# Moving the sums of four from POOL to DVE, and the mean of squares and the weight splits to later places

## The edit

`kd`, `qd` and `vd` are now all made on DVE: keys and queries as four `reduce_sum` a group (two heads each, innermost stride one), values as three `tensor_tensor` additions over 72 partitions where two `reduce_sum` over 128 and 16 partitions stood. The 144 pooled positions are laid out as 72 + 72 in place of 128 + 16, in `vd`, `vquad`, `pdT`, and the transposes and output matmuls that read them. The mean of squares moves from unit 38 to unit 41, its squares and sums by one unit, and the 12 steps of the root are pressed into units 42 to 50. The first three high splits behind the attention on ACT, and the two low ones on POOL, move behind the first two sigmoids and the last four additions of outputs. The loads, waits and counts that follow from this (`ks_done` counts four a group, `vd_done` three) are left out below, as is the 72 + 72 form of transposes, `take_turned` and `values`.

```diff
@@ -30,7 +30,7 @@
 GC = NH * D
 NG = 4
 ND = 4
-HK = (128, SD - 128)
+HK = SD // 2
 NQ = 3
 QD = SD // NQ
 SDP = (NQ - 1) * QD + 64
@@ -64,18 +64,16 @@
 SPLIT_AT = (21, 24, 27, 30, 35, 38)
-SQUARES_AT = (33, 34, 36)
-SUM_SQ_AT = (35, 36, 38)
-MEAN_SQ_AT = 38
-ROOT_AT = tuple(range(39, 51))
-NORM_AT = (51, G_ALL)
-SPLIT_X_AT = (G_ALL, G_ALL)
-
-
-SUM_FOUR_AT = (1, 2, 3, 4, 7, 8)
-FIRST_SUM_FOUR_AT = (3, 4, 5, 6, 7, 8)
-SUM_V_AT = (10, 12)
-ADD_DOWN_AT = (5, 6, 11, 12)
+SQUARES_AT = (34, 35, 37)
+SUM_SQ_AT = (36, 37, 39)
+MEAN_SQ_AT = 41
+ROOT_AT = (42, 43, 44, 45, 46, 47, 48, 48, 49, 49, 50, 50)
+
+
+SUM_FOUR_AT = (1, 3, 5, 7)
+FIRST_SUM_FOUR_AT = (4, 5, 6, 7)
+SUM_V_AT = (10, 11, 12)
+ADD_DOWN_AT = (5, 7, 11, 12)
 ADD_DOWN_OF = (0, 2, 1, 3)
@@ -307,11 +305,12 @@
                         sp.dma_start(dst[QB:QB + HALO, x, NL - 1, :], v[S - HALO:S, :]).then_inc(done, 16)
             def load_vquad(b):
-                ready(sp, vd_done, 2 * b)
+                ready(sp, vd_done, 3 * b)
                 for x in range(2):
-                    v = v_d[batch0(b) + x][:, D * head0(b):D * head0(b) + GC].rearrange("(p r) n -> p r n", r=FACTOR)
-                    sp.dma_start(vquad[0][:, x, :, :], v[0:HK[0], :, :]).then_inc(vq_in, 16)
-                    sp.dma_start(vquad[1][:, x, :, :], v[HK[0]:SD, :, :]).then_inc(vq_in, 16)
+                    for kt in range(2):
+                        v = v_d[batch0(b) + x][S // 2 * kt:S // 2 * kt + S // 2, D * head0(b):D * head0(b) + GC]
+                        sp.dma_start(vquad[:, kt, x, :, :],
+                                     v.rearrange("(p r) n -> p r n", r=FACTOR)).then_inc(vq_in, 16)
             def rows_of(src, b, t0, t1):
                 return src[batch0(b):batch0(b) + 2, :, head0(b):head0(b) + NH, t0:t1].rearrange("b d h s -> (b d) h s")
@@ -404,30 +403,6 @@
                 nc.gpsimd.tensor_tensor(w, w, sums_of(g)[:, :, None].broadcast_to(shape_of(g)),
                                         ALU.mult).then_inc(nrm_done, 1)
-            def sum_four(b, n):
-
-
-                if n == 0:
-                    pool.wait_ge(k_in[b], 16)
-                    if b == 0:
-                        pool.wait_ge(k_part[0], 16)
-                        pool.wait_ge(k_part[1], 16)
-                    ready(pool, qk_done, NU * b)
-                if n == 3:
-                    pool.wait_ge(q_in[b], 16)
-                    if b == 0:
-                        pool.wait_ge(q_part[0], 16)
-                        pool.wait_ge(q_part[1], 16)
-                ready(pool, ks_done, 6 * b + n)
-                if n < 3:
-                    src, dst = kp[b % 2][:, :, HALO:HALO + S], kd[:, :, :]
-                else:
-                    src, dst = qs[b % 2][:, :, :], qd[:, :, 0:SD]
-                src = src.rearrange("p a (s r) -> p a s r", r=FACTOR)
-                r = n % 3
-                nc.gpsimd.tensor_tensor(dst, dst if r else src[:, :, :, 0], src[:, :, :, r + 1],
-                                        ALU.add).then_inc(ks_done, 1)
-
             def add_down(b, x):
                 if x == 0:
@@ -448,19 +423,14 @@
                 b, i = group_of(g), g % NU
                 if g > 0:
                     normalise(g - 1)
-                sum_at = FIRST_SUM_FOUR_AT if b == 0 else SUM_FOUR_AT
-                if i in sum_at:
-                    sum_four(b, sum_at.index(i))
                 if i in ADD_DOWN_AT and b > 0:
                     add_down(b - 1, ADD_DOWN_AT.index(i))
                 if g in SPLIT_AT:
                     split_low(SPLIT_AT.index(g))
             normalise(G_ALL - 1)
-            split_low(PA)
-            split_low(PA + 1)
             for x in range(ND):
                 add_down(NG - 1, x)
-            for n in range(PA + 2, NRAW):
+            for n in range(PA, NRAW):
                 split_low(n)
         @block.scalar
@@ -583,9 +553,6 @@
                 for m in range(KT):
                     nc.scalar.copy(xT[:, m, bass.ds(c * C1, C1)], ACC[m][:, 0:C1]).then_inc(y_done, 1)
-            for n in range(PA, PA + 3):
-                split_high(n)
-
             def chunk(c, par, first=False, last=False, c0=False):
                 for j in range(J1):
                     t, tp = J1 * c + j, j % 2
@@ -598,7 +565,7 @@
                     if not (last and j == J1 - 1):
                         sigmoid(t + 1, (tp + 1) % 2)
                     if c0 and PA + 3 * j + 3 < NPIECE1:
-                        for n in range(PA + 3 * j + 3, PA + 3 * j + 6):
+                        for n in range(PA + (3 * j + 3 if j else 0), PA + 3 * j + 6):
                             split_high(n)
                     if last and j > 0:
                         for n in range(3 * j - 3, min(3 * j, NPIECE2)):
@@ -717,12 +684,36 @@
                 dve.wait_ge(sum_done, g + 1)
                 nc.vector.reciprocal(sums_of(g), sums_of(g)).then_inc(rcp_done, 1)
-            def sum_values(b, half):
-
-                dve.wait_ge(vq_in, 64 * (b + 1))
-                ready(dve, pv_done, NU * b)
-                nc.vector.reduce_sum(vd[half][:, :, :], vquad[half][:, :, :, :].rearrange("p b r n -> p b n r"),
-                                     AX).then_inc(vd_done, 1)
+            def sum_four(b, n):
+
+
+
+                if n == 0:
+                    dve.wait_ge(k_in[b], 16)
+                    dve.wait_ge(q_in[b], 16)
+                    if b == 0:
+                        dve.wait_ge(k_part[0], 16)
+                        dve.wait_ge(k_part[1], 16)
+                        dve.wait_ge(q_part[0], 16)
+                        dve.wait_ge(q_part[1], 16)
+                    ready(dve, qk_done, NU * b)
+                h = slice(n // 2 * 2, n // 2 * 2 + 2)
+                if n % 2 == 0:
+                    src, dst = kp[b % 2][:, h, HALO:HALO + S], kd[:, h, :]
+                else:
+                    src, dst = qs[b % 2][:, h, :], qd[:, h, 0:SD]
+                nc.vector.reduce_sum(dst, src.rearrange("p a (s r) -> p a s r", r=FACTOR), AX).then_inc(ks_done, 1)
+
+            def sum_values(b, n):
+
+                if n == 0:
+                    dve.wait_ge(vq_in, 64 * (b + 1))
+                    ready(dve, pv_done, NU * b)
+                else:
+                    dve.wait_ge(vd_done, 3 * b + n)
+                first = vd[:, :, :, :] if n else vquad[:, :, :, 0, :]
+                nc.vector.tensor_tensor(vd[:, :, :, :], first, vquad[:, :, :, n + 1, :],
+                                        ALU.add).then_inc(vd_done, 1)
             def sum_squares(c, ks):
@@ -782,12 +773,16 @@
                     subtract(g)
                 if g > 0:
                     sums(g - 1)
+                sum_at = FIRST_SUM_FOUR_AT if b == 0 else SUM_FOUR_AT
+                if i in sum_at:
+                    sum_four(b, sum_at.index(i))
                 if i in SUM_V_AT:
                     sum_values(b, SUM_V_AT.index(i))
                 if g in SUM_SQ_AT:
                     sum_squares(0, (SUM_SQ_AT.index(g),))
-                if g in ROOT_AT:
-                    root_step(0, ROOT_AT.index(g))
+                for n in range(12):
+                    if ROOT_AT[n] == g:
+                        root_step(0, n)
             sums(G_ALL - 1)
             dve.wait_ge(misc_in, 16)
             for half in range(2):
...
```

More of the change, by code:

```diff
@@ L117, in fused_kernel @@
         vwin[0] = sb("vwin0", [KW, 2, NL, GC], stack=att)
-        vquad = [sb("vquad0", [HK[0], 2, FACTOR, GC], stack=att), sb("vquad1", [HK[1], 2, FACTOR, GC], stack=att)]
+        vquad = sb("vquad", [HK, 2, 2, FACTOR, GC], stack=att)
         qs[1] = sb("qs1", [128, NH, S], stack=att)
@@ L121, in fused_kernel @@
         vwin[1] = sb("vwin1", [KW, 2, NL, GC], stack=att)
-        vd = [sb("vd0", [HK[0], 2, GC], stack=att), sb("vd1", [HK[1], 2, GC], stack=att)]
+        vd = sb("vd", [HK, 2, 2, GC], stack=att)
         qd = sb("qd", [128, NH, SDP], stack=att)
@@ L127, in fused_kernel @@
         pd = sb("pd", [128, DRING, NQ, SD + 2], stack=att)
-        pdT = [sb("pdT0", [HK[0], 2, NQ, 2, QD], stack=att), sb("pdT1", [HK[1], 2, NQ, 2, QD], stack=att)]
+        pdT = sb("pdT", [HK, 2, 2, NQ, 2, QD], stack=att)
         outd = sb("outd", [128, ND, SD], stack=att)
@@ L333, in _ @@
                     sp.wait_ge(qk_done, NU * (b - 2) + NL)
-                    sp.wait_ge(ks_done, 6 * (b - 1))
+                    sp.wait_ge(ks_done, 4 * (b - 1))
                 load_k(b, 0, S, k_in[b])
@@ L356, in _ @@
                     sp.wait_ge(pv_done, NU * (NG - 2) + NL)
-                    sp.wait_ge(ks_done, 6 * (NG - 1))
+                    sp.wait_ge(ks_done, 4 * (NG - 1))
                 if n == FREE_0:
-                    sp.wait_ge(vd_done, 2 * NG)
+                    sp.wait_ge(vd_done, 3 * NG)
                 if n == FREE_1:
@@ L503, in take_turned @@
                     else:
-                        src = turned_bank(st)[0:HK[kt], 0:128 * NQ].rearrange("p (a h q) -> p a h q", a=NQ, h=2)
```

(16 more changed lines are left out.)

## The computation

```python
# B, H, S, D = 4, 8, 576, 64; factor = 4; Sd = 144; T = B * S = 2304 tokens of 512
q_d = q.reshape(B, H, Sd, factor, D).mean(axis=3)      # k_d, v_d likewise
out_up = repeat(softmax(q_d @ k_d.T / 8) @ v_d, factor)
out_local = softmax(where(|i - j| < factor, q @ k.T / 8, -1e9)) @ v
x = (out_up + out_local) as (T, 512)
xn = x / sqrt(mean(x * x, axis=-1) + 1e-6) * rms_g
y = (silu(xn @ w_gate) * (xn @ w_val)) @ w_out          # 512 -> 1536 -> 512
out = relu(y @ w_in) ** 2 @ w_out2                      # 512 -> 2048 -> 512
```

## Baseline

| | before |
|---|---|
| median of three runs | 1054.68 us |
| the profiled execution's own time | 1050.77 us |
| its span in the profile | 1048.8 us |
| PE busy, whole span | 1005.3 us (96%) |
| DVE, ACT, POOL busy | 417.5, 322.4, 190.1 us |
| attention, to the first gate matmul | about 176.5 us |

### One profiled run, no edit

How to read it: one execution, slowest core, us unless ns; L and a number is a source line. 1 busy time by engine, 2 the same in 40 slices (tenths; PEclk the granted TensorE clock), 3 DMA queues, 4 the chain that set the end, 5 groups by cost and what they waited for, 6 DMA issues and landing times.

```text
span 1048.8 us, 16141 instructions
## 1 busy us (share of the span) xinstructions
PE 1005.3 (96%) x6404; PEld 926.7 (88%) x6404; DVE 417.5 (40%) x763; ACT 322.4 (31%) x698; POOL 190.1 (18%) x175
## 2 busy tenths in 40 slices
PE   6988788899999999999999999999999999999998
PEld 5666565899999999999999999999999999999997
DVE  5666576354353343353443322323333233233322
ACT  3455443433212212212212444222223222232221
POOL 6368572763000000000000553000000000000000
PEclk9678585999999999999999999999999999999999
DMA  9557200330000000000000431000000000000000
GB/s 274 117 161 205 68 21 1 110 126 27 1 1 1 1 1 1 1 1 2 1 1 14 134 125 51 1 1 31 1 9 22 1 31 1 1 31 1 31 1 31
DMA packets 28037, 42.85 MB, mean 41 GB/s; under 512 B 2364, under 2 KB 15036, under 8 KB 27580
## 3 DMA queue, kind: packets, MB, share of 16 engines
q1 hardware_dynamic: 26380, 40.64, 13.1%
q10 hardware_dynamic: 1584, 1.18, 0.4%
HBM read 37.10 MB, written 4.72 MB: 40 GB/s over the span
## 4 chain that ended last, share of the span: by engine, by line
PE 89%; POOL 5%; issue 2%; DVE 2%; ACT 1%; DMA 1%; SPq 0%; DVEq 0%; POOLq 0%; ACTq 0%
PE bank L992 48%; PE bank L1091 19%; PE bank L1023 14%; PE bank L927 2%; POOL qd L428 2%; POOL prob L404 1%; PE bank L968 1%; PE bank L942 1%; POOL kd L428 1%; PE bank L946 1%; PE bank L979 1%; PE bank L921 1%; DMA kp<-k_dram 1%; PE bank L890 0%; POOL xT L438 0%
## 5 line engine op out<-in xcount | busy, mean ns | idle before, releaser
L992 PE MATMUL bank<-xs,wsplitB 128*128 128x384 f32 x2376 | 436.8, 335 | 0.0
L992 PEld LDWEIGHTS bank<-xs,wsplitB 128*128 128x128 f32 x2376 | 416.8, 188 | 6.9
L1091 PE MATMUL bank<-wsplitB 128*128 128x512 f32 x702 | 174.4, 393 | 0.0
L1091 PEld LDWEIGHTS bank<-wsplitB 128*128 128x128 f32 x702 | 130.7, 188 | 23.7
L845 DVE TENSOR_TENSOR prod<-sig 128x384 f32<-128x384 f32 x96 | 53.6, 558 | 222.2 <-ACT sig L638 222.2
L1023 PE MATMUL bank<-hb,wsplitB 128*128 128x384 f32 x720 | 136.0, 336 | 1.4 <-ACT hb L575 1.4
L1023 PEld LDWEIGHTS bank<-hb,wsplitB 128*128 128x128 f32 x720 | 125.7, 188 | 3.0 <-POOL wsplitB L444 1.6
L638 ACT ACTIVATE sig<-bank 128x384 f32<-128x384 f32 x96 | 47.2, 492 | 229.6 <-PE bank L992 229.6
L803 DVE TENSOR_TENSOR prod<-prod,bank 128x384 f32<-128x384 f32 x72 | 39.9, 554 | 193.0 <-PE bank L992 192.9
L575 ACT CAST hb<-prod 128x384 fp32r<-128x384 f32 x72 | 37.0, 514 | 252.5 <-DVE prod L803 252.5
L992 PE MATMUL bank<-xs,wsplitA 128*128 128x384 f32 x504 | 97.1, 345 | 3.1 <-DVE xs L775 3.1
(11 more groups left out here) (76 smaller groups left out, 796.1 us busy)
## 6 DMA issues: line engine op xcount, KB each, us to landing
wrawB<-w_dram SPq DMA_DIRECT2D x56, 256.0 KB, 2.9
out_dram<-work SPq DMA_DIRECT2D x18, 256.0 KB, 2.0
vquad<-v_dram SPq DMA_DIRECT2D x8, 512.0 KB, 4.6
kp<-k_dram SPq DMA_DIRECT2D x3, 1152.0 KB, 8.6
qs<-q_dram SPq DMA_DIRECT2D x3, 1152.0 KB, 13.1
vwin<-v_dram SPq DMA_DIRECT2D x6, 512.0 KB
wrawA<-w_dram SPq DMA_DIRECT2D x12, 256.0 KB, 3.8
vwin<-v_dram SPq DMA_DIRECT2D x2, 320.0 KB
```

The source lines that it names most:

```text
L992: last = mm(bank[:, 0:cols], wslot(n)[:, pw, 128 * k:128 * k + 128], x[:, px, k, 0:cols], start=(i == 0 and k == 0), stop=(i == 2 and k == ...
L1091: last = mm(OUT[par][tt][:, :], gs[:, px, 128 * tt:128 * tt + 128], w[:, pw, :], start=(m == 0 and i == 0), stop=(m == J2 - 1 and i == 2))
```

## Expected

In the attention, the only part that can change, PE was taken to be paced by waits for other engines. Waits, values and splits gave about 17 us, the clock 6: together 23 us, so 1032 us, between 1015 and 1047.

## Timing with the edit

Faster: a run takes 3.5% less time than it did.

| | before | after |
|---|---|---|
| median | 1057.48 us (4 runs) | 1019.34 us (4 runs, 1015.21 to 1024.89) |
| ratio to before | | 0.965, 95% interval 0.958 to 0.972 |
| the profiled execution's own time, its span | 1050.77, 1048.8 us | 1024.89, 1022.9 us |
| attention, to the first gate matmul | 176.5 us | 154.1 us |
| start of the first `project` | 191.7 us | 167.1 us |

The ratio says 3.5% faster: 37 us of 1057, between 30 and 44. In the two profiled executions 25.9 us lie between the spans, less than between the medians: the one before, at 1050.77 us, is faster than all four runs in the table, and the one after is the slowest of its four.

The account below looks back on a forecast made before the run.

Parts of the forecast that it names:

- POOL's sums bound PE: End of the local units of groups 2 and 3: PE waits for POOL's `qd`; removing six additions a group gains 9 us.
- DVE becomes the pace in the local units and little is won in the stage itself: Local units: DVE takes four reductions a group, 5.4 us, so 19 us for nine units, as long as group 1's stage.
- 2 us given back: Attention: 2 us subtracted from the 9 us of `qd` waits, given back to DVE.
- Values, 4 us: Downsampled units: three additions of perhaps 1.2 us replace two blocking reductions of 3.7 us; shorter blocking gains 4 us.
- The mean, 4 us: Attention: 4 us gained of PE's 5.4 us wait for the sum of squares.
- The splits, 1.6 us: Right ahead of the first sigmoid: three splits leave that place, gaining 1.6 us.
- The clock, 6 us: Downsampled units: without PE's stops, part of their slow stretches runs at full clock; all four over 20 us, 6 counted.
- The other side, many small gaps that hold the clock low: Whole attention: DVE's pace gives PE small gaps, clock stays low, attention 178 us, time about 1056 us; no chance of its own.

## Afterwards

### Why the prediction had the side right and the size too small

**The main cause.** POOL stopped holding up PE at the end of each group's local units when DVE took over the sums of keys and queries. With these sums alone put back on POOL, the kernel took 1041.87 us against 1019.34 us, and PE waited 16.7 us in four stops, against 2.1 us. That part did not suffice by itself: with keys and queries on DVE and nothing else changed, the ratio to before was 0.986, where the whole change measured 0.965. DVE still made its values in 3.6 us reductions, and the last addition of squares, for which PE waits, stood behind one; PE waited 8.1 us there. With the value sums as additions too (and their layout of 72 + 72) the ratio was 0.967, with the mean and the splits still at their old places. With the reductions kept, but in the new layout and with mean and splits at their new places, it was 0.976. So most of the gain needs the sums of keys and queries off POOL and, as far as the runs go, one of two ways around the value reductions. Both ways had the new layout in them, and how much of this second step is the layout's was not isolated.

**The time.** 1032 us (1015 to 1047) was forecast and 1019.34 us measured: inside the range, with a gain of 37 us where 23 were counted. Faster by over 1% had 0.84. In the two profiled executions the gain was 25.9 us, close to the 23, but by luck: the one before lay below all four measured times and the one after was the longest of its four.

**POOL's sums bound PE: right, and undersized.** The sum took 9 us of waits for `qd` less 2 given back. It read only groups 2 and 3, 9.2 us; over all four groups the same wait is 15.7 us, and 2.1 us are left after, so 13.6 us went. So the 9 us were 4.6 too small, the clearest such miss that the traces show. Undoing this part cost 22.5 us, more than the wait alone: all four downsampled stages (a group's four units on the sums of four) then ran at a clock of 0.50 to 0.57, and POOL was busy 22.5 of the 24.2 us of group 2's local units.

**DVE becomes the pace in the local units and little is won in the stage itself: right in sum.** A reduction of 1,152 elements was estimated at 1.3 us and took 1.34 and 1.32 us. Nine local units were put at 19 us; the four local stages took 20.6, 21.5, 18.9 and 22.6 us. Without the waits for `qd` they were 79.2 us together before and 81.5 after, 2.3 us longer, as the "2 us given back" had it. Group 1's, which the prediction put at about 19 us without its wait, took 20.2; group 2's fell from 25.2 to 18.9 us, of which 4.3 us were its wait. That DVE paces these stages was not tested by a run.

**Values, 4 us: undersized, and its link to the rest was missed.** An addition took 1.2 us where it ran undisturbed (estimated 1.2), 1.30 and 1.45 us on average. With the reductions alone put back in the changed kernel the cost was 8.4 us, or 11 by the ratios. The larger miss is that the terms were added up as if they stood alone. DVE works in program order: with keys and queries on it and the values still in 3.6 us pieces, the last addition of squares ended behind such a piece, and PE stood 8.1 us for it at the mean's matmul, against 3.2 us with the additions.

**The mean, 4 us: the wait went, but the mean's place was not its cause.** Before the change too the last addition of squares stood right behind a value reduction (3.59 us at 119.59 us, the addition at 123.12 us, the matmul at 123.71 us), and PE waited 5.4 us. The prediction counted this wait under the mean's place and the reductions under another term. With mean and root put back alone the kernel took 1020.47 us, 1.1 us more, and PE waited 3.0 us for the squares.

**The splits, 1.6 us: right on the chain, not seen in the time.** Put back, they stood in the chain with 1.55 us, and the kernel took 1018.88 us, no more than the changed one.

**The clock, 6 us: right in kind; no run isolates its size.** The mean granted clock (the third number from the end) over the attention, to the first gate matmul, before:

```profile
0.00:176.50 176.50, 142.29 (x1764) 105.39 (x1765) 115.39 (x232) 82.42 (x229) 105.43 (x109) 0.76 0.47 126
```

in the changed kernel, in its slowest execution:

```profile
0.00:154.10 154.10, 128.29 (x1765) 99.04 (x1765) 121.82 (x252) 81.76 (x229) 77.47 (x85) 0.84 0.62 144
```

and in the kernel with the splits alone put back, which runs the same attention, near the median:

```profile
0.00:145.40 145.40, 118.11 (x1764) 92.03 (x1765) 120.98 (x252) 80.62 (x229) 77.21 (x85) 0.90 0.64 153
```

With the two levels of 1.2 and 2.4 GHz, 0.76 means 85 us at the lower one (2 × 0.24 × 176.5), 0.84 means 49 us and 0.90 means 29 us. By an estimate from these, the 36 us fewer are worth at most 18 us, and the 56 us fewer at most 28, as half their work would have been done anyway; where PE waited at the lower clock they are worth nothing. So 6 us may well have been too few, and the spread between two executions of the same attention is as large as the term. The clock alone does not decide: with the values as reductions it was 0.87 over the attention, which took 154.6 us. In the Trainium skill, "TensorE: Matmul & The Clock Gate", section "What's actually happening", has the clock set by how busy PE has been recently. The trace agrees in kind: in the kernel with POOL's sums the downsampled stages of groups 1 and 2, each behind a stop for POOL, ran at 0.50.

**The other side, many small gaps that hold the clock low: did not come.** In group 2's local units PE was busy 18.56 of 18.90 us at a clock of 0.96.

**A cost that the prediction did not have.** POOL's multiplication of `pd` went from 1175 to 1751 ns on average, 9.2 us over 16 of them (28.0 less 18.8), and PE waits 6.0 us for it. With the mean and the root steps at their old places it took nearly as long, 1663 ns, but PE waited 0.5 us for it, so the wait goes with the later places; its size varies, as it was 3.9 us where the splits alone were put back. The last section shows beside what the multiplication is slow.

### What to carry to other kernels

When work moves from a late engine to another, look at what the other has in its program order between the consumers: one long instruction there delays everything behind it. So do not add up the terms of parts that share an engine, or of two parts that take away the same wait; run one part alone and the whole without it, and see whether the two add up. Before a wait is put down to the place of the consumer, look at what stands right ahead of the producer. And count a wait over all its occurrences, not in the stretch where it is seen best.

### What the runs showed of the hardware

**Two engines hold each other up, by the kind of instruction.** DVE and POOL in the kernel after (start us, us, line, operation):

```profile
...
137.09 1.21 DVE L715 TENSOR_TENSOR vd<-vquad 72x1024 f32<-72x1024 f32 x1
137.25 2.28 POOL L403 TENSOR_TENSOR pd<-pd,smd 128x432 f32<-128x432 f32 x1 [1.73 <-DVE smd L685]
...
138.22 0.55 DVE L748 SCALAR_TENSOR_TENSOR work<-work 128x384 f32<-128x384 f32 x1
138.80 1.15 DVE L743 TENSOR_TENSOR work<-work 128x384 f32<-128x384 f32 x1
...
```

and in the kernel before:

```profile
...
165.35 3.70 DVE L724 TENSOR_REDUCE vd<-vquad 16x512 f32<-16x2048 f32 x1
...
165.72 0.90 POOL L404 TENSOR_TENSOR pd<-pd,smd 128x432 f32<-128x432 f32 x1
...
```

Beside a reduction with one input the multiplication took 0.90 us. Beside an addition and a step of the root, which read two SBUF inputs each, it took 2.28 us and ended at 139.53 us, 0.8 us behind the second of them (138.22 and 0.55); the DVE operation that was issued while POOL worked stretched in turn, to 1.15 us from 0.53. The Trainium skill, "SBUF — State Buffer", section "Who interferes with whom", says that a DVE instruction with two SBUF inputs contends with a POOL instruction that reads SBUF, and that a `tensor_reduce` never does on this chip. The rows above agree with both. But with the values as reductions one `pd` took 3.93 us under a 3.75 us reduction with an addition of squares next in DVE's order:

```profile
97.03 3.75 DVE L711 TENSOR_REDUCE vd<-vquad 72x512 f32<-72x2048 f32 x1
...
98.08 3.93 POOL L403 TENSOR_TENSOR pd<-pd,smd 128x432 f32<-128x432 f32 x1
...
100.69 0.55 DVE L719 TENSOR_TENSOR work<-work 128x384 f32<-128x384 f32 x1
```

It ended 0.8 us behind that addition. In the three kernels whose values are reductions (before, keys and queries alone, reductions put back) 24 `pd` start under such a reduction. In 16 cases DVE's next instruction had at most one SBUF input, and all 16 took 0.90 to 0.92 us. In eight it had two: four took 0.90 or 0.91 us as well, and four took 3.93, 4.02, 4.67 and 4.76 us, each ending 0.8 us behind that instruction. So a reduction does not slow POOL where nothing with two inputs follows it; what follows it can, and what sets the four long cases apart from the four short ones was not tested.

**Stride and partitions.** The reduction over a stride of 256 floats took 3.70 us for 2,048 elements (1.8 ns each), the one over neighbouring floats 1.33 us for 1,152 (1.15 ns each). The first took the same on 16, 72 and 128 partitions: 3.67, 3.70 and 3.70 us.

**The same code at either clock.** The changed kernel and the one with the mean put back run the same instructions in group 1's downsampled units, and ahead of them differ only in one addition of outputs on POOL, a unit earlier or later. These took, in the changed kernel,

```profile
61.00:76.20 15.20, 14.28 (x130) 10.57 (x130) 9.52 (x19) 8.59 (x27) 9.53 (x9) 0.60 0.42 73
```

and in the other

```profile
61.20:69.70 8.50, 8.49 (x132) 6.65 (x134) 7.70 (x17) 7.39 (x24) 5.87 (x5) 1.00 0.60 117
```

15.2 us at a mean clock of 0.60 and 8.5 us at 1.00. PE had been busy 21.28 of 21.50 us in the local units before the slower one. With only the splits put back, which changes nothing in the attention, the stage took 10.1 us at 1.00, of which PE was busy 8.56. Such a stretch more or less may be part of the 10 us between runs of the changed kernel; no run follows it up. One profiled execution should not be taken for the size of an effect of a few microseconds here.
